# Fewer warming matmuls in a fused attention and expert kernel, with gate loads, a weight subtraction and some low parts moved

**Profile.** One profiled execution on the slowest core, in us unless ns is written; L12 is line 12 of the kernel. 1 busy time (PEld: TensorE's weight loads), 2 busy tenths in 40 slices (PEclk: granted clock), 3 DMA queues, 4 the chain that ended last, 5 costly groups with the idle time before them and its releaser, 6 DMA issues.

```text
span 469.8 us, 9523 instructions
## 1 busy us (share of the span) xinstructions
PE 448.3 (95%) x2980; PEld 409.2 (87%) x2980; DVE 339.2 (72%) x726; ACT 233.2 (50%) x494; POOL 212.2 (45%) x222
## 2 busy tenths in 40 slices
PE   7999999889999999999999997899999999999993
PEld 3788798789999999999999983589989999999893
DVE  5699899799997677767775757876576665765662
ACT  1697777498886667666666647212332223400000
POOL 3477777321121112111111100897499985986101
PEclk9999999999999999999999995999999999999997
DMA  4966776311201000100010087444854346412000
GB/s 130 298 185 161 193 185 177 91 45 44 70 3 43 0 1 1 42 0 0 0 42 0 0 273 262 112 134 138 233 144 135 113 135 218 140 62 80 20 10 2
DMA packets 36211, 46.08 MB, mean 98 GB/s; under 512 B 15596, under 2 KB 29040, under 8 KB 36176
## 3 DMA queue, kind: packets, MB, share of 16 engines
q1 hardware_dynamic: 33396, 38.02, 27.6%
q0 software_dynamic: 1824, 5.09, 3.9%
q10 hardware_dynamic: 956, 2.51, 1.5%
HBM read 41.57 MB, written 5.08 MB: 99 GB/s over the span
## 4 chain that ended last, share of the span: by engine, by line
PE 87%; DVE 5%; issue 2%; ACT 1%; POOL 1%; ACTq 0%; DVEq 0%; POOLq 0%
PE ps L1305 19%; PE ps L1307 19%; PE ps L1306 18%; PE ps L1242 4%; PE ps L1174 4%; PE ps L1483 3%; PE ps L1209 2%; PE ps L1321 2%; PE ps L1319 2%; PE ps L1348 2%; PE ps L1221 2%; PE ps L1250 2%; PE ps L1457 2%; PE ps L1455 2%; PE ps L1232 1%
## 5 line engine op out<-in xcount | busy, mean ns | idle before, releaser
L550 POOL TENSOR_SCALAR u_buf<-u_buf 128x384 f32<-128x384 f32 x64 | 33.8, 528 | 149.7 <-ACT u_buf L675 149.7
L570 POOL TENSOR_TENSOR wts<-raw,wts 128x1024 fp32r<-128x1024 f32 (+2 forms) x39 | 84.4, 2207 | 7.6 <-ACT wts L751 7.6
L751 ACT ACTIVATE wts<-raw 128x1024 fp32r<-128x1024 f32 (+2 forms) x42 | 40.1, 982 | 82.1 <-DMA raw<-w 82.1
L915 DVE SCALAR_TENSOR_TENSOR n_buf<-u_buf 128x384 f32<-128x384 f32 x64 | 35.5, 555 | 37.6 <-POOL u_buf L550 37.6
L1305 PE MATMUL ps<-wts,g_hi 128*128 128x320 f32 x192 | 59.5, 310 | 2.3 <-DVE g_lo L932 2.3
L1307 PE MATMUL ps<-wts,g_lo 128*128 128x320 f32 x192 | 59.3, 309 | 0.0
L1306 PE MATMUL ps<-wts,g_hi 128*128 128x320 f32 x192 | 59.0, 307 | 0.0
L675 ACT ACTIVATE u_buf<-ps 128x384 f32<-128x384 f32 x64 | 31.3, 489 | 45.8 <-PE ps L1321 45.7
L1305 PE MATMUL ps<-wts,hT 128*128 x152 | 48.5, 319 | 0.0
L1307 PE MATMUL ps<-wts,hT 128*128 x152 | 47.0, 309 | 0.0
L1306 PE MATMUL ps<-wts,hT 128*128 x152 | 46.9, 309 | 0.0
(11 more groups left out here) (227 smaller groups left out, 1165.0 us busy)
## 6 DMA issues: line engine op xcount, KB each, us to landing
raw<-w SPq DMA_DIRECT2D x14, 512.0 KB, 5.3
raw<-w SPq DMA_DIRECT2D x14, 480.0 KB, 6.0
raw<-w SPq DMA_DIRECT2D x14, 256.0 KB, 6.7
stage<-w_out SPq DMA_DIRECT2D x5, 480.0 KB
raw<-w SPq DMA_DIRECT2D x7, 320.0 KB, 7.7
stage<-w_in SPq DMA_DIRECT2D x4, 512.0 KB
kT_sb<-kT SPq DMA_DIRECT2D x24, 80.0 KB
sig_o<-o_gate ACTq DMA_DIRECT2D x3, 640.0 KB, 5.0
```

What stands on the lines that cost most here:

```text
L550: pool.tensor_scalar(u_buf[b][:], u_buf[b][:], E20, 0.0, ALU.min, ALU.max).then_inc(c_done, 1)
L570: pool.tensor_tensor(lo, src, hi.bitcast(F32), ALU.subtract).then_inc(raw_lo, 1)
L751: act.activation(hi, src, ACT.Copy).then_inc(raw_hi, 1)
L915: dve.scalar_tensor_tensor(out=n_buf[b][:], in0=u_buf[b][:], scalar=2.0, in1=u_buf[b][:], op0=ALU.add, op1=ALU.mult).then_inc(n_done, 1)
```

**Starting point.**

| what | value |
|---|---|
| time, median of 3 | 472.88 us (470.97 to 527.63) |
| the profiled execution: time, span | 471.57 us, 469.8 us |
| mean granted TensorE clock | 0.984 |
| busy TensorE / VectorE / ScalarE / GpSimd | 95% / 72% / 50% / 45% |
| share of the chain that ended last: TensorE, VectorE | 87%, 5% |

**Reference program.**

```python
# attention, per step t
m_new = np.maximum(f_gate[:, :, t] + m, i_gate[:, :, t])
f_stab = np.exp(f_gate[:, :, t] + m - m_new)
i_stab = np.exp(i_gate[:, :, t] - m_new)
C = f_stab[:, :, None, None] * C + i_stab[:, :, None, None] * np.einsum('bhd,bhe->bhde', vt, kt)
n = f_stab[:, :, None] * n + i_stab[:, :, None] * kt
denom = np.maximum(np.abs(np.einsum('bhd,bhd->bh', n, qt)[:, :, None]), 1.0)
y[:, :, t] = sigmoid(o_gate[:, :, t]) * np.einsum('bhde,bhe->bhd', C, qt) / denom
...
# MISH network on x = y as (1536, 320)
h = x @ w_in
x = (h * np.tanh(np.log1p(np.exp(h)))) @ w_out
...
# experts
logits = x @ w_gate
e_idx = np.argmax(logits, axis=1)
gate_w = softmax(logits)[chosen];  eom = sigmoid(x @ w_output_gate)
out[mask] = gate_w[mask, None] * eom[mask, e, None] * (np.maximum(x[mask] @ w1[e], 0.0) @ w2[e])
```

**Modification.** Warming matmuls in front of `from_state` (in usual tiles) and of `turn_x` go, so that two of four stay in a usual attention tile; four are added behind the last gate logits, and the row of 18 behind the routing becomes 16. The loads of two thirds of the output gates move behind ScalarE's first exponentials, and the sync engine no longer waits for `mrow` before it loads tile 1. GpSimd subtracts each MISH weight piece in two halves; the second follows the masking and waits for the decay of the state. In the first MISH group the splitting of the expert's weights starts one slot later, and in slot 2 the low part of g is made first. VectorE splits two pieces of expert 1 instead of three (GpSimd takes the third), and GpSimd gathers seven blocks instead of eight before its pieces.

```diff
@@ -56,7 +56,7 @@
 E20 = float(np.exp(np.float32(20.0)))
 PAD_TOKEN = 4096.0
 CONSTS = 16
-RAW_DVE = 3
+RAW_DVE = 2
 XS_SEMS = 4
 NR = TILES * HEADS
 LOW = 32
@@ -74,7 +74,7 @@
 WARM = 1
 MORE_WARM = 2
 START_WARM = (4, 1, 2, 4, 8, 3)
-WARM_RANKS, WARM_ROWS, WARM_FIRST = 8, 18, 3
+WARM_LOGITS, WARM_RANKS, WARM_ROWS, WARM_FIRST = 4, 8, 16, 3
 
 def build_program(nc, qT, kT, k_tok, v_tok, i_gate, f_gate, o_gate, w_in, w_out, w_gates, w1, w2, out):
     base = (nc.sbuf_base + 31) // 32 * 32
@@ -401,7 +401,6 @@
                 sp.wait_ge(mhl_ready, j + 1)
                 sp.dma_start(mrow[LOW * j:LOW * j + TILES, :].bitcast(F32).rearrange("t (h i) -> t h i", h=HEADS),
                              mhl[:, j, :].bitcast(F32)).then_inc(mrow_in, 16)
-            sp.wait_ge(mrow_in, 32)
             load_tile(1)
             mish_piece(0)
             mish_piece(1)
@@ -486,26 +485,27 @@
             pool.memset(marker[:], 0.0).then_inc(raw_lo, 1)
             n_split = 0
 
-            def split_piece(hi, lo, src):
+            def split_piece(hi, lo, src, half):
 
                 nonlocal n_split
-                n = n_split
-                rows = lo.shape[0]
-                pool.wait_ge(piece_hi, n + 1)
-                pool.tensor_tensor(lo[:], src[0:rows], hi[0:rows].bitcast(F32), ALU.subtract).then_inc(piece_lo, 1)
-                n_split += 1
-
-            def mish_split(n):
+                w = lo.shape[-1] // 2
+                cols = slice(half * w, (half + 1) * w)
+                pool.wait_ge(piece_hi, n_split + 1)
+                ins = pool.tensor_tensor(lo[:, cols], src[:, cols], hi[:, cols].bitcast(F32), ALU.subtract)
+                if half == 1:
+                    ins.then_inc(piece_lo, 1)
+                    n_split += 1
+
+            def mish_split(n, half):
                 s = stage[n % 2]
                 if n < 2 * NKC:
-                    c, half = n // 2, n % 2
-                    at_ = c * FF + half * 1024
+                    at_ = n // 2 * FF + n % 2 * 1024
                     split_piece(wts[:, W_IN_HI + at_:W_IN_HI + at_ + 1024],
-                                wts[:, W_IN_LO + at_:W_IN_LO + at_ + 1024], s[:])
+                                wts[:, W_IN_LO + at_:W_IN_LO + at_ + 1024], s[:], half)
                 else:
                     c0, cn = W_OUT_PIECES[n - 2 * NKC]
                     a, b = c0 * DM, (c0 + cn) * DM
-                    split_piece(wts[:, W_OUT_HI + a:W_OUT_HI + b], wts[:, W_OUT_LO + a:W_OUT_LO + b], s[:, 0:b - a])
+                    split_piece(wts[:, W_OUT_HI + a:W_OUT_HI + b], wts[:, W_OUT_LO + a:W_OUT_LO + b], s[:, 0:b - a], half)
 
             def weigh_k(t):
 
@@ -536,12 +536,16 @@
             weigh_k(1)
             for t in range(1, TILES):
                 pool.wait_ge(xtile_done, t)
-                mish_split(t - 1)
+                mish_split(t - 1, 0)
                 if t < TILES - 1:
                     mask_exps(t + 1)
-                    if (t + 1) % CHUNKS != CHUNKS - 1:
-                        weigh_k(t + 1)
-            mish_split(TILES - 1)
+                if t % CHUNKS != CHUNKS - 1:
+                    pool.wait_ge(decayed, updates(t))
+                mish_split(t - 1, 1)
+                if t < TILES - 1 and (t + 1) % CHUNKS != CHUNKS - 1:
+                    weigh_k(t + 1)
+            mish_split(TILES - 1, 0)
+            mish_split(TILES - 1, 1)
 
             def clamp(q, m):
 
@@ -569,13 +573,13 @@
                 pool.wait_ge(raw_hi, (e - 1) * PIECES_PER_EXPERT + j + 1)
                 pool.tensor_tensor(lo, src, hi.bitcast(F32), ALU.subtract).then_inc(raw_lo, 1)
 
-            for b in range(8):
+            for b in range(7):
                 load_rows(b)
             for j in range(RAW_DVE, PIECES_PER_EXPERT):
                 split_raw(1, j)
             for j in range(PIECES_PER_EXPERT):
                 split_raw(2, j)
-            for b in range(8, BLOCKS):
+            for b in range(7, BLOCKS):
                 load_rows(b)
             for e in range(SLOTS, EXPERTS):
                 for j in range(PIECES_PER_EXPERT):
@@ -611,9 +615,6 @@
             act.wait_ge(m_ready, 1)
             act.wait_ge(col_copied, 1)
             act.activation(r96[:], m96[:], ACT.Exp, bias=m_col[:], scale=-1.0).then_inc(r_exp, 1)
-            act.wait_ge(mrow_in, 32)
-            for c in range(1, 3):
-                load_ogate(c)
 
             def exps_of(t):
 
@@ -649,6 +650,9 @@
                 act.activation(wts[:, a:a + w], stage[t % 2][:, 0:w], ACT.Copy).then_inc(piece_hi, 1)
 
             exps_of(0)
+            act.wait_ge(mrow_in, 32)
+            for c in range(1, 3):
+                load_ogate(c)
             open_gate(0)
             exps_of(1)
             piece_lead(0)
@@ -713,11 +717,12 @@
                 slot(0, m, first=True)
                 if m == 0:
                     turn_hi(TILES - 1)
-                    continue
-                if m == 1:
+                if m == 2:
                     act.wait_ge(xT_lo, 2 * TILES)
-                first_hi(m - 1)
-            first_hi(FCH - 1)
+                if m >= 2:
+                    first_hi(m - 2)
+            for m in range(FCH - 2, FCH):
+                first_hi(m)
             with act.Fori(1, GROUPS) as n:
                 for m in range(FCH):
                     slot(n, m)
@@ -907,6 +912,14 @@
 
                 s = n * FCH + m
                 b, b1 = m % 2, (m + 1) % 2
+                def part_lo():
+                    dve.wait_ge(hi_done, s - 1)
+                    if not (first and m < 4):
+                        dve.wait_ge(y_made, s - 3)
+                    dve.tensor_tensor(g_lo[b][:], g_buf[b][:], g_hi[b][:].bitcast(F32), ALU.subtract).then_inc(lo_done, 1)
+
+                if first and m == 2:
+                    part_lo()
                 if not last:
                     dve.wait_ge(c_done, s + 1)
                     if not (first and m < 2):
@@ -925,11 +938,8 @@
                         dve.wait_ge(hi_done, s - 2)
                         dve.wait_ge(lo_done, s - 2)
                     dve.tensor_tensor(g_buf[b1][:], q_buf[b1][:], w_buf[b1][:], ALU.mult).then_inc(g_done, 1)
-                if not (first and m < 2):
-                    dve.wait_ge(hi_done, s - 1)
-                    if not (first and m < 4):
-                        dve.wait_ge(y_made, s - 3)
-                    dve.tensor_tensor(g_lo[b][:], g_buf[b][:], g_hi[b][:].bitcast(F32), ALU.subtract).then_inc(lo_done, 1)
+                if not (first and m < 3):
+                    part_lo()
 
             def keep_acc(n):
                 dve.wait_ge(y_made, n * FCH + FCH)
@@ -957,11 +967,12 @@
                 slot(0, m, first=True)
                 if m == 0:
                     turn_lo(TILES - 1)
-                    continue
-                if m == 1:
+                if m == 2:
                     dve.wait_ge(piece_lo, MISH_PIECES)
-                first_lo(m - 1)
-            first_lo(FCH - 1)
+                if m >= 2:
+                    first_lo(m - 2)
+            for m in range(FCH - 2, FCH):
+                first_lo(m)
             with dve.Fori(1, GROUPS) as n:
                 for m in range(FCH):
                     slot(n, m)
@@ -1216,7 +1227,7 @@
                 if carried(t) > 1:
                     pe.wait_ge(inter_scaled, carried(t) - 1)
                 pe.wait_ge(state_done, 2 * updates(t - 1))
-                keep_warm(INTER_PS, WARM if t % CHUNKS != CHUNKS - 1 else MORE_WARM)
+                keep_warm(INTER_PS, 0 if t % CHUNKS != CHUNKS - 1 else MORE_WARM)
                 for j in range(PAIRS):
                     mm = pe.matmul(ps[:, INTER_PS, 2 * j * V1:2 * (j + 1) * V1], hcols(qT_sb[p], j, P),
                                    hcols(state, j, 2 * V1), start=True, stop=True)
@@ -1256,7 +1267,7 @@
                 pe.wait_ge(xtile_done, t + 1)
                 if not is0(t):
                     pe.wait_ge(xT_lo, 2 * t)
-                keep_warm(T_PS, WARM)
+                keep_warm(T_PS, 0)
                 turn(xtile, x_turned)
 
             pe.wait_ge(consts, 6)
@@ -1406,6 +1417,7 @@
                 else:
                     pe.wait_ge(x2T_done, GTILES * (GROUPS - 1) + 1 + i // 2)
                 last_logits(i)
+            keep_warm(EY_PS, WARM_LOGITS)
 
 
             pe.wait_ge(mask_done, 1)
```

**After the run.** New time over old: 1.086, so slower.

| | before | after |
|---|---|---|
| time, median | 487.19 us | 512.82 us (510.68 to 513.73) |
| ratio, 95% interval | | 1.086 (1.078 to 1.094): slower |
| profiled execution: time, span | 471.57, 469.8 us | 511.92, 510.1 us |
| its mean granted TensorE clock | 0.984 | 0.892 |
| first product of the MISH network starts at | 87.33 us | 126.80 us |

Two of the four executions of the kernel before took 501.50 and 527.63 us; the ratio leaves them out, and sets the new kernel against 471 to 473 us.

What follows compares the result with a forecast made beforehand. The prediction held that neither TensorE nor VectorE alone sets the attention tile's period, so a gain needs both shortened. Its terms summed to about 6.5 us, from some 472.0 us to 465.5 us, range 461.5 to 470.0.

Steps and rivals of the forecast that it cites:

- The step that failed: Usual attention tile: the second half of GpSimd's weight subtraction starts behind the state's decay, which frees about 0.6 us on VectorE.
- The counter-case: Attention tiles: fewer warming matmuls let the clock fall to half in half of the tiles, about 485 us; slower by over 2%, chance 0.07.
- A usual tile: Attention: TensorE drops warming matmuls at 0.23 us each, VectorE's decay stops waiting; 0.45 us in eight tiles, about 4 us.
- this return: Usual attention tile: part of the freed 0.6 us returns, since the weighing of k ends later and may meet VectorE's gating products.
- The earlier first exponentials: ScalarE's first exponentials come earlier, which gives perhaps 0.3 us.
- First MISH group: TensorE's 1.69 us wait for the first low part of g shrinks with less work in front; 1.4 us back.
- Routing: Before the first gathered block: four earlier warming matmuls hold the clock, two fewer shorten the row; 0.8 us, the gather permitting.
- two pieces instead of three for VectorE: Expert 1's weight splitting: two split pieces for VectorE instead of three gain little, since TensorE then ends last.

**Why the prediction was wrong.**

The forecast was 465.5 us; the kernel took 512.82 us.

**The main cause.** In the changed kernel TensorE waits 1.31 us for kT of tile 3 (the transposed keys, which the sync engine loads), near 31 us; the granted clock falls there from 1.00 to 0.50 (2.4 to 1.2 GHz), and stays at 0.50 until 130 us, in the first MISH products. Meanwhile a usual tile takes 11.1 us, not 6.2, and the attention ends 39.5 us later, of 40.3 us that the span grew. Loading kT and qT ahead of the weight piece that the sync engine loaded before them, and changing nothing else (below: with early loads), brings the changed kernel to 468.64 us, with a mean granted clock of 0.984 to 0.992 in six of six executions (0.984 to 0.988 in the kernel before beside it). Holding back that one load, and the loads queued behind it, in the kernel before, which keeps all its warming matmuls, costs 48 us (519.63 us).

**The step that failed.** GpSimd's subtraction of a weight piece was cut in two halves, and the second waits until VectorE has multiplied the state by its decay. The prediction took this second half as free: it "starts behind" the decay of the state, "which frees about 0.6 us". It followed VectorE, which gains by it, and not the other user of the subtraction's end: the stage buffer, in which the weight pieces land. That end releases the load of the next piece, and kT stands behind it in the sync engine's order. With the subtraction whole again and ahead of the masking, and all else as changed, that load goes out at 22.99 us; in the changed kernel it goes out at 25.72 us, 2.73 us later, and 1.0 us later than before. TensorE meanwhile comes 1.6 us earlier to the product that needs kT (0.8 us earlier with the dropped warming matmuls put back). The prediction has no term for this meeting.

**The counter-case** named the right effect with the wrong trigger and too small a price: a fall of the clock by fewer warming matmuls, for half of the tiles, 485 us, the strongest way to a slower kernel, which had a chance of 0.07. Nine of twelve tiles ran at half clock. With both warming matmuls put back into the changed kernel it still took 517.05 us. That the dropped ones matter is possible, but not shown: dropping them alone from the kernel before gave 494 to 498 us in three executions of four and 473.52 us in one, with the clock falling at the border between the two sequences in the profiled one; but with early loads and the two still dropped, it fell in none of six, and three of twenty executions of the kernel before, which has them, took 501.50 to 527.63 us too. What decides in the single execution, where no load is late, is left open.

The Trainium skill, "TensorE: Matmul & The Clock Gate", section "HAM oscillation — how this bites in real kernels", tells of a kernel whose waits for DMA, some 3 to 5 us each, return TensorE to half clock at every step. This case agrees in kind, with a shorter wait: 1.31 us for a load, then 0.50. Here the products behind the wait did not bring the clock back for 99 us.

**A usual tile, 0.45 us less in eight tiles (about 4 us)**, from two warming matmuls fewer on TensorE and a decay that no longer waits for GpSimd on VectorE. Mis-sized, even at full clock. With the subtraction whole and the two warming matmuls dropped a tile takes 76.24 - 70.11 = 6.13 us, as before the change (6.13 us by the same VectorE operation, 65.79 to 71.92): TensorE's 0.46 us are worth nothing, since VectorE sets the period. With the halves and early loads it is 6.01 us (VectorE's timeline of that kernel):

```profile
69.34 1.28 DVE L838 TENSOR_TENSOR prob<-ps,exp_sb 128x512 f32<-128x512 f32 x2
...
70.94 0.70 DVE L866 TENSOR_TENSOR state<-state,a_all 104x328 f32<-104x328 f32 x1
...
73.70 0.48 DVE L885 SCALAR_TENSOR_TENSOR rden<-y_sb 128x8 f32<-128x8 f32 x1
...
75.35 1.28 DVE L838 TENSOR_TENSOR prob<-ps,exp_sb 128x512 f32<-128x512 f32 x2
```

The decay falls from 1.13 to 0.70 us, but a 128x8 operation, 0.17 us before, now takes 0.48 us beside GpSimd's weighing of k, which ends later: 0.43 won, 0.31 given back, 0.12 us a tile. The prediction named this return and guessed it too small. The Trainium skill, "SBUF — State Buffer", section "Who interferes with whom", says that a VectorE instruction with two SBUF inputs contends with a GpSimd instruction that reads SBUF, and that the one that comes later blocks. The decay agrees: 1.13 us beside the whole subtraction, 0.49 us with none beside it.

**The earlier first exponentials, 0.3 us** (gate loads moved behind them). Probably larger: with early loads VectorE comes to the probabilities of the second tile at 20.08 us, not 21.02; but 0.28 us of that is a product of the first tile which takes 0.48 us, not 0.76, and no run moves the gate loads alone.

**First MISH group, 1.4 us**, from a wait of 1.69 us for the first low part of g. Wrong. With early loads the first low part is there without a wait, but the second one is waited for:

```profile
92.88 0.41 PE L1326 MATMUL ps<-wts,g_hi 128*128 128x320 f32 x1
...
97.13 0.41 PE L1326 MATMUL ps<-wts,g_hi 128*128 128x320 f32 x1 [1.28 <-DVE g_lo L929]
```

From the first MISH product to the copy of the last group's result that kernel takes 275.62 - 84.02 = 191.60 us; before it took 278.71 - 87.33 = 191.38 us. In all of the MISH network TensorE waits 2.3 us for low parts in both kernels. The wait moved; nothing came back.

**Routing, 0.8 us, and two pieces instead of three for VectorE, taken as worth little.** The stretch from that copy to the first gathered block took 297.06 - 278.71 = 18.35 us before; with early loads it takes 293.39 - 275.62 = 17.77 us, 0.58 us less, and in the changed kernel itself 335.92 - 318.53 = 17.39 us, 0.96 us less: about right. Of the two reasons given one held: the row of warming matmuls behind the routing takes 5.17 us with 16 of them and early loads, and took 5.75 us with 18, which is the 0.58 us. The other did not: the four added ones were to hold the clock, but the eight behind the ranking took 3.61 us there, as long as before. Further on, with early loads, TensorE waits 1.0 us for GpSimd's subtraction in the expert stage, a wait that the trace before does not have:

```profile
PE ps L1326 <- POOL wts L584: 1.0, 1, 1.0
```

That the piece moved to GpSimd causes it is not shown: the changed kernel has the same piece there and no such wait.

**What the change is worth without the late load** is therefore, as far as the kernel with early loads tells it, 468.64 us against 470.83 us, not the 6.5 us of the sum. By one profile of each (spans of 467.4 and 469.8 us) that is about 3.3 us in the attention (first MISH product at 84.02, not 87.33 us) and 0.6 us in the routing, less 0.2 us in the MISH network and 1.3 us in the expert stage.

**What to carry to other kernels.**

When an instruction is moved later, list everything that its end releases, and follow each of them, the refill of the buffer and the loads queued behind that refill above all; a transfer that TensorE needs should not stand behind a larger one that waits for another engine. Read the granted clock before the busy shares: a TensorE at 10.00 of 10 us and half clock looks like a full one. Where small products run with waits between them, a wait of one to two microseconds can cost far more than itself (1.31 and 2.36 us were followed by losses of 40 and 48 us here, while waits of 0.73 and 0.81 us left the clock at 1.00), so a change that brings the engine sooner to its data needs the data sooner as well.

**What was not expected of the hardware.**

A wait of 1.31 us was followed by 99 us at half clock, though TensorE was busy 10.00 of 10 us there by the records. A row of 16 warming matmuls took 5.24 us and brought the clock back to 1.00, where the attention's own products had not done so. Executions of one and the same kernel differed in whether the clock fell: with only the two warming matmuls dropped, 473.52 us in one and 494 to 498 us in three. In the routing of the changed kernel with kT and qT loaded early, the four added warming matmuls did not keep the clock up: the eight behind the ranking took 3.61 us there, as long as before.
